# Two sets of hT and of turned planes in a mixture-of-experts loop, with the join of the planes on ScalarE

## What was changed

There are two sets of `hT_hi`/`hT_lo` and two buffers of turned planes, chosen by the tile's parity. The second product stays two tiles behind the first to the last tile. Both halves of the planes are joined by ScalarE, where VectorE joined one. VectorE copies y of a tile one tile later, and the last three y are copied by ScalarE. The first four token tiles of the dense FFN are combined by VectorE, where GpSimd did it.

```diff
-NEAR = TILES - 4
+LOOPED = BY_PE + 2
 ...
-            last_hT_hi = sb("last_hT_hi", [P, KF, P], F32R, where=room)
-            last_hT_lo = sb("last_hT_lo", [P, KF, P], F32R, where=room)
+            odd_hT_hi = sb("odd_hT_hi", [P, KF, P], F32R, where=room)
+            odd_hT_lo = sb("odd_hT_lo", [P, KF, P], F32R, where=room)
+            hT_of = [(hT_hi, hT_lo), (odd_hT_hi, odd_hT_lo)]
 ...
 # SyncE, turn_halves
-                    if t > BY_PE:
-                        sp.wait_ge(joined[part], t - BY_PE)
-                    sp.dma_start_transpose(hT_halves[:, part]...
+                    if t >= BY_PE + 2:
+                        sp.wait_ge(joined[part], t - BY_PE - 1)
+                    sp.dma_start_transpose(hT_halves_of[t % 2][:, part]...
 # GpSimd
-            def combine_early(m):
...
 # ScalarE
-            def join(t):
-                act.wait_ge(halves_turned[1], 16 * (t - BY_PE + 1))
-                act.wait_ge(hT_lo_ready, t * 2)
-                nc.scalar.copy(row_words[:, 1], hT_halves[:, 1]).then_inc(joined[1], 1)
-                act.wait_ge(joined[1], t - BY_PE + 1)
+            def join(t, odd):
+                for part in range(2):
+                    act.wait_ge(halves_turned[part], 16 * (t - BY_PE + 1))
+                    act.wait_ge(hT_lo_ready, t * 2 + part - 1)
+                    nc.scalar.copy(row_words[:, part], hT_halves_of[odd][:, part]).then_inc(joined[part], 1)
+            def hT_of_row(t, odd):
+                act.wait_ge(tiles_done, t)
+                for part in range(2):
+                    act.wait_ge(joined[part], t - BY_PE + 1)
+                    nc.scalar.activation(half_of(hT_of[odd][0], part), h_row[:, part * BANK:(part + 1) * BANK], ACT.Relu).then_inc(hT_hi_ready, 1)
-            def tile(t):
+            def tile(t, odd):
                 halve(t)
                 xT_out(t + 1)
-                act.wait_ge(tiles_done, t)
-                hT_of_row(t - 1, 0)
-                hT_of_row(t - 1, 1)
-                store_row(t - 2)
-                join(t)
+                join(t - 1, 1 - odd)
+                hT_of_row(t - 1, 1 - odd)
+            with act.Fori(0, (TILES - 2 - LOOPED) // 2) as j:
+                for i in range(2):
+                    t = j * 2 + (LOOPED + i)
+                    store_row(t - 3)
+                    tile(t, (LOOPED + i) % 2)
 ...
+            y_out(TILES - 3, y_bank)
+            hT_of_bank(TILES - 1, BY_PE)
+            y_out(TILES - 2, last_y_bank)
+            y_out(TILES - 1, y_bank)
 # VectorE
-            def join(t):
-                dve.wait_ge(halves_turned[0], 16 * (t - BY_PE + 1))
-                dve.wait_ge(hT_lo_ready, t * 2 - 1)
-                nc.vector.tensor_copy(row_words[:, 0], hT_halves[:, 0]).then_inc(joined[0], 1)
-            def tile(t):
+            def tile(t, odd):
                 halve(t)
                 xT_out(t + 1)
-                y_out(t - 2)
-                hT_of_row(t - 1, 0)
-                hT_of_row(t - 1, 1)
-                join(t)
+                hT_of_row(t - 1, 1 - odd)
+            with dve.Fori(0, (TILES - 2 - LOOPED) // 2) as j:
+                for i in range(2):
+                    t = j * 2 + (LOOPED + i)
+                    y_out(t - 3)
+                    tile(t, (LOOPED + i) % 2)
 ...
+            for m in range(TW):
+                combine(0, m)
 # TensorE, the end
+            tile(TILES - 2, TILES % 2, *row_of(TILES - 1))
+            before_last, old, newer = weights_of(TILES - 3), weights_of(TILES - 2), weights_of(TILES - 1)
             first_of(TILES - 1, newer)
+            second_of(TILES - 3, (TILES - 3) % 2, before_last, free_after=TILES - 4)
+            turn_h(BY_PE, last_h_row)
+            second_of(TILES - 2, TILES % 2, old, bank=last_y_bank)
+            second_of(TILES - 1, (TILES - 1) % 2, newer, free_after=TILES - 3)
```

More of the change, by code:

```diff
@@ L181, in build @@
             x_first = sb("x_first", [P, FIRST, DM], where=room)
-            last_h_row = x_first[:, 0:F // DM, :].rearrange("p r d -> p (r d)")
+            last_h_row = x_ring[:, 4:4 + F // DM, :].rearrange("p r d -> p (r d)")
             xT_hi = sb("xT_hi", [P, KD, P], F32R, where=room)
@@ L187, in build @@
             hT_lo = sb("hT_lo", [P, KF, P], F32R, where=room)
-            last_hT_hi = sb("last_hT_hi", [P, KF, P], F32R, where=room)
-            last_hT_lo = sb("last_hT_lo", [P, KF, P], F32R, where=room)
+            odd_hT_hi = sb("odd_hT_hi", [P, KF, P], F32R, where=room)
+            odd_hT_lo = sb("odd_hT_lo", [P, KF, P], F32R, where=room)
+            hT_of = [(hT_hi, hT_lo), (odd_hT_hi, odd_hT_lo)]
             h_halves = sb("h_halves", [P, 2, 2, BANK], U16, where=room)
             y_row = sb("y_row", [P, DM], where=room)
-            hT_halves = sb("hT_halves", [P, 2, 2, BANK], U16, where=room)
+            even_hT_halves = sb("even_hT_halves", [P, 2, 2, BANK], U16, where=room)
+            odd_hT_halves = x_first[:, 0:F // DM, :].rearrange("p r d -> p (r d)").bitcast(U16).rearrange("p (b half f) -> p b half f", b=2, half=2)
+            hT_halves_of = [even_hT_halves, odd_hT_halves]
         with ExitStack() as room:
@@ L244, in build @@
         first_picked = [sem(f"first_picked{i}") for i in range(TW)]; picked = [sem(f"picked{i}") for i in range(2)]
-        first_term = sem("first_term"); pool_term = sem("pool_term"); spare_filled = sem("spare_filled"); combined = sem("combined")
+        first_term = sem("first_term"); spare_filled = sem("spare_filled"); combined = sem("combined")
         f_x_turned = sem("f_x_turned"); f_xT_hi_ready = sem("f_xT_hi_ready"); f_xT_lo_ready = sem("f_xT_lo_ready")
@@ L443, in turn_halves @@
                     sp.wait_ge(halved[part], t - BY_PE + 1)
-                    if t > BY_PE:
-                        sp.wait_ge(joined[part], t - BY_PE)
-                    sp.dma_start_transpose(hT_halves[:, part].rearrange("p a (c m) -> p (a c) m", m=P), h_halves[:, part].rearrange("p a f -> p (a f)")).then_inc(halves_turned[part], 16)
+                    if t >= BY_PE + 2:
+                        sp.wait_ge(joined[part], t - BY_PE - 1)
+                    sp.dma_start_transpose(hT_halves_of[t % 2][:, part].rearrange("p a (c m) -> p (a c) m", m=P), h_halves[:, part].rearrange("p a f -> p (a f)")).then_inc(halves_turned[part], 16)
             for t in range(FIRST, FIRST + RING):
@@ L462, in _ @@
                 turn_halves(t)
-            for t in range(TILES - 2, TILES):
+            for t in range(TILES - 3, TILES):
                 sp.wait_ge(y_ready, t + 1)
@@ L687, in _ @@
             settled()
-            def combine_early(m):
[L691 to L696, removed]
             for i in range(NT):
-                if i == TW:
-                    for m in range(TW):
-                        combine_early(m)
                 if i >= TW:
@@ L852, in h_out, with hT_of_bank @@
                 nc.scalar.activation(to, h_bank[:], ACT.Relu).then_inc(h_ready, 1)
-            def hT_of_bank(turned_before, to=hT_hi):
+            def hT_of_bank(t, turned_before):
                 act.wait_ge(h_turned, turned_before + 1)
                 for part in range(2):
-                    nc.scalar.copy(half_of(to, part), hT_bank[:, part * BANK:(part + 1) * BANK]).then_inc(hT_hi_ready, 1)
+                    nc.scalar.copy(half_of(hT_of[t % 2][0], part), hT_bank[:, part * BANK:(part + 1) * BANK]).then_inc(hT_hi_ready, 1)
             def halve(t):
@@ L864, in halve, with y_out @@
                 nc.scalar.copy(h_halves[:, 0], bank_words[:, 0]).then_inc(halved[0], 1)
-            def join(t):
-                act.wait_ge(halves_turned[1], 16 * (t - BY_PE + 1))
-                act.wait_ge(hT_lo_ready, t * 2)
-                nc.scalar.copy(row_words[:, 1], hT_halves[:, 1]).then_inc(joined[1], 1)
-                act.wait_ge(joined[1], t - BY_PE + 1)
[L873 to L877, removed]
+            def join(t, odd):
[8 more added lines that the diff above has]
+                    nc.scalar.activation(half_of(hT_of[odd][0], part), h_row[:, part * BANK:(part + 1) * BANK], ACT.Relu).then_inc(hT_hi_ready, 1)
+            def y_out(t, bank):
+                act.wait_ge(tiles_done, t + 2)
+                act.wait_ge(y_stored, 16 * t)
+                nc.scalar.copy(y_row[:], bank).then_inc(y_ready, 1)
             def store_row(t):
@@ L910, in _ @@
                 xT_out(t + 1)
-                hT_of_bank(t)
+                hT_of_bank(t, t)
                 if t == 1:
@@ L917, in _ @@
             xT_out(BY_PE + 1)
[L918 to L922, removed]
-            h_out(TILES - 1, last_h_row)
-            hT_of_bank(BY_PE, last_hT_hi)
+            tile(BY_PE + 1, (BY_PE + 1) % 2)
+            with act.Fori(0, (TILES - 2 - LOOPED) // 2) as j:
[3 more added lines that the diff above has]
+                    tile(t, (LOOPED + i) % 2)
+            store_row(TILES - 5)
+            tile(TILES - 2, TILES % 2)
+            store_row(TILES - 4)
```

(73 more changed lines are left out.)

## What the kernel has to compute

```python
x = attn_out.transpose(0, 2, 1, 3).reshape(1536, 512)    # block-sparse attention
# mixture of experts: 8 experts, two chosen for each token
for e in range(8):
    for k in range(2):
        mask = top2[:, k] == e
        h = np.maximum(x[mask] @ w1[e], 0.0)              # 512 -> 1024
        out[mask] += top2_w[mask, k, None] * (h @ w2[e])  # 1024 -> 512
# then a dense FFN
h = out @ w_in                                            # 512 -> 2048
return np.maximum(0.01 * h, h) @ w_out                    # 2048 -> 512
```

## Where the time went without the edit

| | |
|---|---|
| median of three runs | 766.98 us |
| profiled execution | 767.0 us, span 765.3 us |
| PE / DVE / ACT / POOL busy | 96% / 54% / 35% / 49% of the span |
| PE waiting for DVE xT_lo (200 to 560 us) | 12.4 us in 9 waits |
| expert tiles in the loop over pairs | until about 434 us |
| end of the last expert tile | 493.2 us |

### Profiler output for the unedited kernel

How to read it: one execution, slowest core, us unless ns; L and a number is a source line. 1 busy time by engine, 2 the same in 40 slices (tenths; PEclk the granted TensorE clock), 3 DMA queues, 4 the chain that set the end, 5 groups by cost and what they waited for, 6 DMA issues and landing times.

```text
span 765.3 us, 13129 instructions
## 1 busy us (share of the span) xinstructions
PE 735.7 (96%) x4307; PEld 597.5 (78%) x4308; DVE 411.2 (54%) x660; ACT 267.1 (35%) x440; POOL 375.8 (49%) x318
## 2 busy tenths in 40 slices
PE   8899999999999989989989899999999999999998
PEld 7677667877877778777877788888888888888886
DVE  5777562125677975777757964355443234342223
ACT  4787842213242333332333233253222222222221
POOL 8598736499999884937929943800110000000000
PEclk9999999999999999999999999999999999999999
DMA  9998836978787765745857844370211010010001
GB/s 182 237 252 244 260 121 220 374 262 219 201 239 200 219 180 148 201 142 145 225 176 192 216 117 125 98 260 1 56 30 55 27 28 27 0 55 0 1 1 55
DMA packets 129081, 110.77 MB, mean 145 GB/s; under 512 B 97800, under 2 KB 101040, under 8 KB 129008
## 3 DMA queue, kind: packets, MB, share of 16 engines
q1 hardware_dynamic: 110864, 58.45, 29.3%
q0 software_dynamic: 12464, 43.79, 19.2%
q10 hardware_dynamic: 5712, 7.99, 3.2%
HBM read 75.24 MB, written 23.59 MB: 129 GB/s over the span
## 4 chain that ended last, share of the span: by engine, by line
PE 78%; DVE 8%; DMA 7%; issue 4%; ACT 1%; POOL 1%; SPq 0%; ACTq 0%; DVEq 0%; POOLq 0%
PE p L1592 32%; PE p L1720 6%; PE p L1722 6%; PE p L1721 6%; PE p L1735 6%; PE p L1737 6%; PE p L1736 6%; DVE h_row L1204 4%; DMA x_ring<-x_tokens,token_of 3%; DMA x_by_tile<-x_ring 2%; PE p L1392 2%; PE p L1381 2%; PE p L1412 2%; PE p L1577 1%; DMA x_row<-x_by_tile 1%
## 5 line engine op out<-in xcount | busy, mean ns | idle before, releaser
L604 POOL TENSOR_TENSOR w_lo<-stage,w_hi 128x1024 fp32r<-128x1024 f32 x56 | 135.9, 2426 | 1.6
L1592 PE MATMUL p<-w_hi,xT_hi 128*128 x240 | 96.4, 402 | 14.2 <-DVE xT_lo L1180 12.9
L1209 DVE SCALAR_TENSOR_TENSOR hT_lo<-h_row,hT_hi 128x512 fp32r<-128x512 f32 x48 | 106.8, 2260 | 3.8 <-ACT hT_hi L877 3.8
L1275 DVE SCALAR_TENSOR_TENSOR f_h<-p,f_h 128x512 f32<-128x512 f32 x48 | 33.2, 691 | 119.9 <-ACT f_h L936 119.9
L1592 PE MATMUL p<-w_lo,xT_hi 128*128 x240 | 94.9, 395 | 0.0
L705 POOL DMA_INDIRECT y_pick<-y_by_tile,slots x20 | 19.5, 973 | 153.6 <-PE p L1707 129.1
L1592 PE MATMUL p<-w_hi,xT_lo 128*128 x240 | 94.8, 395 | 0.0
L1592 PE MATMUL p<-w_hi,hT_hi 128*128 x232 | 93.7, 404 | 0.0
L1592 PE MATMUL p<-w_lo,hT_hi 128*128 x232 | 90.7, 391 | 0.0
L1592 PE MATMUL p<-w_hi,hT_lo 128*128 x232 | 90.6, 390 | 0.0
L597 POOL TENSOR_SCALAR w_hi<-stage 128x1024 fp32r<-128x1024 f32 x56 | 59.6, 1065 | 55.3 <-PE p L1592 52.8
(11 more groups left out here) (252 smaller groups left out, 1316.6 us busy)
## 6 DMA issues: line engine op xcount, KB each, us to landing
stage<-in_moe_w POOLq DMA_DIRECT2D x48, 512.0 KB, 4.6
w_land<-in_moe_w SPq DMA_DIRECT2D x16, 512.0 KB, 6.1
y_by_tile<-y_row ACTq DMA_DIRECT2D x29, 256.0 KB, 4.0
x_by_tile<-x_ring SPq DMA_DIRECT2D x28, 256.0 KB, 5.1
x_row<-x_by_tile SPq DMA_DIRECT2D x28, 256.0 KB, 3.9
x_tokens<-x_out SPq DMA_DIRECT2D x12, 256.0 KB, 5.7
v_win<-in_v SPq DMA_DIRECT2D x6, 384.0 KB, 6.2
out<-f_y SPq DMA_DIRECT2D x9, 256.0 KB, 2.0
```

The source lines that it names most:

```text
L604: pool.tensor_tensor(w_lo[:, par, cols], stage[:, c % STAGES, :], w_hi[:, par, cols].bitcast(F32), ALU.subtract).then_inc(lo_split, 1)
L1209: nc.vector.scalar_tensor_tensor(out=half_of(to, part), in0=h_row[:, part * BANK:(part + 1) * BANK], scalar=0.0, in1=half_of(hi, part).bit ...
L1592: last = nc.tensor.matmul(bank, a, w, start=(c == 0 and i == 0), stop=(c == left_hi.shape[1] - 1 and i == 2))
```

## Timing with the edit

The edit saved 1.2% of the run time.

The changed kernel takes 756.98 us (median of 4 runs, 756.25 to 761.76), the kernel before 767.3 us beside it: ratio 0.9875, 95% interval 0.9834 to 0.9917. That is 10.3 us faster, where 16 had been forecast; the time lies inside the forecast range, 6 us above its likeliest value. The profiled execution took 756.29 us, its span is 754.5 us.

What follows compares the result with a forecast made beforehand. PE was taken as the bound, but not alone, at 11.4 us an expert tile; 14 and 4 us of losses made 18 us to win, less 1 to 2 for late hT_lo, giving 751 us, range 747 to 759.

Steps and rivals of the forecast that it cites:

- under 1.4 us and unstretched: Expert tile loop: ScalarE takes the join at 1.37 us, unstretched, making its work about 6 us a tile.
- nothing would be lost at the end of the tile stage: End of the expert tiles: PE has the same matmuls and already ran without gaps from 442 to 493 us; counted as nothing.
- waits for xT_lo and behind them at a lower clock: Expert tile loop: PE loses 14 us from 249.57 to 434.36 and 4 us from 188.56 to 249.57.
- 16 to 17 were expected: Expert tile loop: nearly all of 18 us won back, less 1 to 2 us.
- 1 to 2 us for late hT_lo: Expert tile loop: deduction from the 18 us gain for stretches where hT_lo comes late.
- the second set lets hT_hi and hT_lo run during the second product: Expert tile loop: both run during PE's second product instead of in the 6 us of the next first product.
- The reason given for the old waits: Expert tile loop: VectorE's join, 4.13 us at 403.05, delays the halves and xT_lo that PE wants.
- nearly 14 us of work a tile: VectorE's tile with GpSimd busy: 7.6 + 3.7 + 1.2 + 0.7 + 0.7 us against PE's 11.4; the change brings about 10.
- The rival: Tile loop: ScalarE's joins wait on the previous hT_lo, busy tiles stall as before; 770 us; no separate chance, slower overall 0.04.

## Afterwards

### Why the prediction was right in direction and range, and which steps of it failed

**What caused the gain.** Taking the join off VectorE. With everything else of the change in place and the join of one half put back on VectorE, the kernel took 775.6 us instead of 757.0; with the kernel before left as it was and only the join moved to ScalarE, 760.5 instead of 767.3. All the rest of the change without the move (second sets of hT and of planes, y a tile later, the new end) made the kernel 8.3 us slower. That the join was the thing to take away, that ScalarE would do it in under 1.4 us and unstretched, and that nothing would be lost at the end of the tile stage, all came out: ScalarE took 2.61 us for two joins, VectorE combined the first four token tiles from 473.4 to 478.3 us while PE was still at work until 482.4, and the first product of the dense FFN began 2.6 us after the last expert product, against 2.5 before.

**Where the microseconds came from.** The profiled spans differ by 10.8 us. PE's waits between 180 and 480 us fell from 13.7 us (12.4 for xT_lo) to 8.0. The kernel before also lost 1.7 us at the lower clock behind its wait at 334.92 and as much behind the one at 434.36 (granted clock 0.86 over 430 to 442 us); the changed kernel ran at 1.00 throughout the loop. For the first (window, length, busy of PE, PEld, DVE, ACT and POOL, PE's granted clock, DMA share, GB/s):

```profile
334.90:342.00 7.10, 7.08 (x24) 5.69 (x25) 2.24 (x4) 2.36 (x2) 0.00 (x0) 0.76 0.46 127
```

That PE lost time in waits for xT_lo and behind them at a lower clock, as the prediction said, is thus shown. The remaining 1.8 us are not the change's: before tile 5 PE waited that long for a load of rows in the kernel before and not at all in the changed one; in the six experiments this wait was 0 to 2.5 us, so it is chance.

**The size was off: 10 us came where 16 to 17 were expected.** The prediction allowed 1 to 2 us for late hT_lo. The missing microseconds went into a new wait. In the kernel before VectorE copied y and then made hT_lo, because hT_lo had to wait for the same product as y. With two sets hT_lo no longer waits, goes first, and y stands behind it: 0.68 us of work behind up to 8.45 us. PE waited up to 2.43 us for its bank, and ScalarE, whose store of y stands ahead of the halves, 61.5 us in all. With y copied by ScalarE the kernel took 747.4 us, 9.6 less, and PE's waits in the loop fell from 8.0 us to 0.3. The failed step is the sentence that the second set lets hT_hi and hT_lo run during the second product: true, but the prediction did not ask what then stands behind them in VectorE's one queue. That the time fell inside the stated range is in part luck: the range had no room set aside for this wait, which cost 9.6 us.

**The reason given for the old waits failed in the main too.** The prediction said that VectorE had nearly 14 us of work a tile beside GpSimd, more than PE's 11.4, and that the change brings it to 10. It added the longest cases of each instruction; its 3.7 us for the join lies between 3.30 and 4.13, both measured, and the 7.55 us of the two hT_lo are from 372.69, beside the splits, not from 385.69, where GpSimd was idle and they took 1.27. Over many tiles VectorE had time enough: busy 191.7 of 250 us in the kernel before (190 to 440 us). Two runs bear on it. With an idle copy of the size of y's left on VectorE the time stayed at 746.6 us. With the join left on VectorE, so that nearly the whole alleged load was there, but y on ScalarE, it was 751.8 us, where a load above PE's pace should have kept the kernel near its old time. Some of the load remains in that run: PE's two gaps, 3.2 us together, each came 4 to 5 us after an hT_lo pair of 7.55 us had ended only just in time.

What the kernel before could not do is average it. With a single set hT_lo starts only when PE's second product ends, so each tile's chain has to fit into one tile by itself. VectorE's rows of the kernel before, behind the 7.55 us of hT_lo from 372.69, then PE's:

```profile
380.16 3.30 DVE L1204 COPY h_row<-hT_halves 128x1024 uint16<-128x1024 uint16 x1
383.36 1.20 DVE L1198 COPY h_halves<-p 128x1024 uint16<-128x1024 uint16 x1
384.49 0.67 DVE L1180 TENSOR_TENSOR xT_lo<-p,xT_hi 128x512 fp32r<-128x512 f32 x1
...
385.69 1.27 DVE L1209 SCALAR_TENSOR_TENSOR hT_lo<-h_row,hT_hi 128x512 fp32r<-128x512 f32 x2
```

```profile
385.39 0.49 PE L1592 MATMUL p<-w_hi,xT_hi 128*128 x1 [1.97 <-DVE xT_lo L1180]
```

With y's 0.67 that chain is 13.4 us against 11.4, and PE waited 1.97 us for xT_lo. The next one, from 385.69, took 4.6 us, and its slack was lost, since nothing may start early. The second set gives that slack back, but only once no one waits for y in the same queue. This account is read from the rows and fits the run with the join on VectorE and y on ScalarE; no run tested a second set in the kernel before by itself.

**PE's loop.** The prediction had no term for it. In the changed kernel PE sat idle 0.35 to 1.31 us at four turns of its loop, 3.5 us together, with all operands ready for microseconds. The chain that ended last puts 9% of the span on GpSimd, since its splits of weights happened to end 0.6 to 1.2 us earlier at three of them:

```profile
PE 78%; POOL 9%; issue 7%; DVE 3%; ACT 2%; ACTq 0%; POOLq 0%; DVEq 0%
```

PE did not need them: with its loop written out it began the same tiles 0.3 to 0.4 us before the same splits ended, and with y on ScalarE 0.1 to 0.6 us before. With the loop written out the gaps vanished (750.2 us), and with the loop kept and y on ScalarE one of 0.3 us was left. In the changed kernel each of the four came one product after PE had been held for y (0.2 to 2.4 us), but their size does not follow that hold, and with the join on VectorE and y on ScalarE such a gap, 1.54 us, also came at tile 8, where the loop does not turn. The Trainium skill ("Runtime: NRT & Kernel Launch", Instruction fetch mechanics) names a fetch of instructions as the price of a branch whose target has left the window. The trace speaks against that here: between 186 and 440 us, with 11 rounds of the loop, the instruction queues moved 4 packets, none within 6 us of a gap. What takes the time stays open.

**The rival.** It held that hT_lo would slip behind xT_lo, with 770 us as its time. What came was related, a late y instead of a late hT_lo, and only with the join kept on VectorE did the time go that high (775.6 us, with 18.6 us of waits for y).

### What to carry to other kernels

When a second buffer lets a long instruction start earlier, list what now stands behind it in its engine's queue, and who waits for that; a short copy that frees a PSUM bank belongs on a queue where nothing long is ahead of it. Don't add up the longest case of each instruction to a load per tile: ask whether the waits let the engine average over tiles, and test with an idle copy of the same size: if the time stays, the copy cost by its place in the order and not by its length. Before believing a chain that runs through an engine for its whole length, look whether the waiting instruction needs what that engine makes.

### What the runs showed of the hardware

Beside GpSimd's splits VectorE's instructions on SBUF were stretched, those that read PSUM were not. In the kernel before the join took 0.74 to 4.15 us and an hT_lo 0.67 to 4.26 us, while the halves and xT_lo, read from PSUM, stayed at 1.2 and 0.7 us; ScalarE's join of the same shape stayed at 1.34 to 1.38 us. The Trainium skill ("SBUF — State Buffer", SBUF: two separate sides) calls the pair of ports that VectorE and GpSimd share an exclusive lock, where whoever comes first holds it for its whole instruction; the trace agrees that VectorE stands still, and not on who comes first. In the kernel before GpSimd's w_lo ran from 380.42 to 382.84 us, its usual 2.4 us; the join that VectorE had begun at 380.16, 0.26 us earlier, ended 0.62 us after it, at 383.46. The join of 4.13 us, from 403.05, also began before a w_lo (403.14) and ended 0.61 us after that w_lo and the w_hi behind it.

Unexpected was how much of this stretching is harmless. Between 186 and 450 us the hT_lo took 87 us in the changed kernel and 96 us with y on ScalarE, and the second was 9.6 us faster.

A short hold of PE can be followed by a lower clock, but need not be. In the changed kernel with the join back on VectorE the granted clock was 0.81 over the 9 us behind a wait of 2.53 us, and in the changed kernel it stayed at 1.00 behind one of 2.43 us.
